# Expert weights of a mixture-of-experts kernel: one piece under way at a time instead of two

## The edit

In `load_raw` the loop issues a piece and then waits. Before, it waited for the landing of the piece ahead of the one just issued, so two were under way. Now it waits for the piece just issued. The semaphore `raw_done_s` is counted up once more for each expert; no engine waits for it. Nothing else differs: sizes, buffers, order and the other waits are the same.

```diff
                     sp.dma_start(raw[part][:, c * CH:(c + 1) * CH], source(m * CH, (m + 1) * CH)).then_inc(raw_s[part][c], 16)
-                    if m:
-                        part, c = divmod(m - 1, n)
-                        sp.wait_ge(raw_s[part][c], e * 16)
-                        sp.sem_inc(raw_done_s, 1)
+                    sp.wait_ge(raw_s[part][c], e * 16)
+                    sp.sem_inc(raw_done_s, 1)
```

## What the kernel has to compute

```python
B, H, S, D = 4, 8, 768, 64          # 3072 tokens of 512
def _moe2_ref(x, w_gate, w_output_gate, w1, w2):   # w1 (8, 512, 1024), w2 (8, 1024, 512)
    logits = x @ w_gate
    e_idx = np.argmax(logits, axis=1)
    ...
    for e in range(E):
        mask = e_idx == e
        h = np.maximum(x[mask] @ w1[e], 0.0)
        ye = h @ w2[e]
        out[mask] = gate_w[mask, None] * eom[mask, e, None] * ye

x = _attn_ref(...)                   # windowed attention, heads put side by side
x = _moe_ref(x, w_in, w_out, g_ln)   # product, softmax gating, layer norm, product
return _moe2_ref(x, w_gate, w_output_gate, w1, w2)
```

## The kernel as it stood

| | |
|---|---|
| median of 3 runs | 701.57 us (700.68 to 702.6) |
| profiled execution | 699.54 us, its span 697.8 us |
| TensorE (PE) busy | 671.7 us, 96% |
| VectorE (DVE) busy | 495.8 us, 71% |
| ScalarE (ACT) busy | 349.5 us, 50% |
| GpSimd (POOL) busy | 235.2 us, 34% |
| loads of `raw_w` | 56 of 512 KB, median 5.2 us from issue to landing |
| first and last start of such a load | 362.8 and 610.4 us |
| PE's share of the chain that ended last | 82% |

### Its profile

How to read it: one execution, slowest core, us unless ns; L and a number is a source line. 1 busy time by engine, 2 the same in 40 slices (tenths; PEclk the granted TensorE clock), 3 DMA queues, 4 the chain that set the end, 5 groups by cost and what they waited for, 6 DMA issues and landing times.

```text
span 697.8 us, 16319 instructions
## 1 busy us (share of the span) xinstructions
PE 671.7 (96%) x5070; PEld 576.9 (83%) x5071; DVE 495.8 (71%) x801; ACT 349.5 (50%) x779; POOL 235.2 (34%) x484
## 2 busy tenths in 40 slices
PE   7788999999999999999999979999999999999997
PEld 6677889989989998998998767888888888788885
DVE  5777888888888888887926547645868676667542
ACT  3564566666665665664535327224544445454220
POOL 3112443464421121111120344444443544345341
PEclk9899999999999999999999999999999999999999
DMA  9916898688577567633236588954989797974431
GB/s 320 321 27 143 226 232 208 193 219 207 164 174 191 144 159 195 145 120 108 57 107 207 164 251 208 247 140 105 253 219 280 190 281 227 242 171 105 103 96 56
DMA packets 69161, 125.73 MB, mean 180 GB/s; under 512 B 10431, under 2 KB 43455, under 8 KB 68993
## 3 DMA queue, kind: packets, MB, share of 16 engines
q1 hardware_dynamic: 43872, 84.62, 44.4%
q0 software_dynamic: 9408, 24.07, 11.7%
q10 hardware_dynamic: 15840, 16.52, 10.9%
HBM read 73.78 MB, written 14.09 MB: 126 GB/s over the span
## 4 chain that ended last, share of the span: by engine, by line
PE 82%; DVE 5%; DMA 4%; issue 3%; ACT 2%; ACTq 1%; SPq 1%; POOL 0%; DVEq 0%; POOLq 0%
PE banks L1448 74%; PE banks L1484 3%; PE banks L1466 2%; DMA r_quads<-r_sb 1%; DMA x_quads<-xs 1%; DMA q_sb<-q_t 1%; ACTq L839 1%; DVE slots_hi_lo L1388 1%; ACT prob L728 1%; DVE hmax L1067 1%; PE banks L1599 1%; DVE uT_lo L1050 1%; DMA u_quads<-u_sb 1%; DMA prob_quads<-prob 0%; ACT uT_hi L776 0%
## 5 line engine op out<-in xcount | busy, mean ns | idle before, releaser
L1448 PE MATMUL banks<-slots_hi_lo,rT_hi 128*128 128x512 f32 x464 | 143.3, 390 | 0.2 <-issue 0.2
L1448 PE MATMUL banks<-slots_hi_lo,xsT_hi 128*128 128x512 f32 x464 | 124.9, 391 | 5.7 <-issue 3.6
L1448 PEld LDWEIGHTS banks<-slots_hi_lo,xsT_hi 128*128 128x128 f32 x464 | 86.5, 188 | 25.7 <-issue 8.0
L1448 PEld LDWEIGHTS banks<-slots_hi_lo,rT_hi 128*128 128x128 f32 x464 | 86.8, 188 | 18.9 <-issue 1.0
L1448 PE MATMUL banks<-slots_hi_lo,rT_lo 128*128 128x512 f32 x232 | 90.3, 389 | 0.0
L1448 PE MATMUL banks<-wout_hi,uT_hi 128*128 128x264 f32 x384 | 81.3, 293 | 2.5 <-DVE probT L1046 1.3
L1448 PE MATMUL banks<-wout_hi,uT_lo 128*128 128x264 f32 x384 | 77.9, 284 | 0.0
L1448 PE MATMUL banks<-wout_lo,uT_hi 128*128 128x264 f32 x384 | 77.9, 284 | 0.0
L648 POOL DMA_DIRECT2D x_quads<-xs x108 | 61.1, 571 | 49.0 <-DMA xs<-x_rows,rows_now 43.6
L1448 PE MATMUL banks<-slots_hi_lo,xsT_lo 128*128 128x512 f32 x232 | 71.5, 389 | 0.0
L1254 DVE TENSOR_TENSOR rT_lo<-banks,rT_hi 128x1024 fp32r<-128x1024 f32 x29 | 35.5, 1225 | 48.0 <-ACT rT_hi L850 45.8
(11 more groups left out here) (183 smaller groups left out, 1230.4 us busy)
## 6 DMA issues: line engine op xcount, KB each, us to landing
raw_w<-experts SPq DMA_DIRECT2D x56, 512.0 KB, 5.2
r_quads<-r_sb ACTq DMA_DIRECT2D x104, 128.0 KB
u_quads<-u_sb SPq DMA_DIRECT2D x88, 128.0 KB, 3.4
v_sb<-v_win SPq DMA_DIRECT2D x24, 384.0 KB, 5.0
k_sb<-k_win SPq DMA_DIRECT2D x22, 384.0 KB, 3.8
prob_quads<-prob SPq DMA_DIRECT2D x63, 128.0 KB, 3.8
x_quads<-xs POOLq DMA_DIRECT2D x108, 64.0 KB
x_rows<-x SPq DMA_DIRECT2D x24, 264.0 KB, 2.1
```

What stands on the lines that cost most here:

```text
L1448: ins = mm(o, lhs, rhs(part, k, n), start=(k == first and lhs is not None and part == 0 and parts == (0, 1)), stop=(k == final and parts = ...
```

## On the chip

New time over old: 1.0046, so close to no change.

With one piece under way at a time the kernel takes 704.17 us (median of 20 runs, 699.46 to 708.6), against 700.63 us for the kernel before in the same series (20 runs, 697.06 to 703.17). The ratio is 1.0046, 95% interval 1.003 to 1.0062. The change costs about 3.5 us. The profiled execution took 701.98 us, its span 700.2 us, 2.4 us longer than before, so it shows a mild case of the loss.

The account below looks back on a forecast made before the run. The prediction took TensorE to bound the kernel where the loads run. From 701.6 us it took about 1 us of the early gap and added about 0.3 us of lateness: 700.9 us, range 697.8 to 704.5 us.

Parts of the forecast that it names:

- That TensorE bounds the stage: Where the loads run, TensorE is busy for all 20.00 us of 520 to 540; the change can win back at most about 5 us.
- That a lone load is quicker: Expert loads: one alone was estimated to take 4.2 us, against 5.2 us beside its neighbour and 3.5 us at best.
- The slack: Loader, last four experts: maybe 2 us further behind with each, but w2 pieces are asked for some 45 us after first load.
- A wait of less than 1 us: TensorE's path, at 5.6 us a piece: no wait for late loads or one under 1 us; about 0.3 us in the sum.
- The interval from one load to the next: SyncE's lone loads: issue about 4.4 us from one to the next, 35 us for an expert instead of some 24.
- The strongest way to the other side: Lone loads take 5 us or more, loader lags 7 us per expert, TensorE stops 1.5 us at each of four: 707 us.
- The gain of 1 us from the early gap: TensorE's gap near the stage's start: about 1 us less, as the tile's small transfers meet one load and not two.

## Review

### Why the prediction was wrong

The forecast was 700.9 us, 0.7 us under the 701.57 us that the kernel before had shown. The kernel became slower by 0.46%, 704.17 against 700.63 us. The time lay inside the stated range, the direction did not: slower by over 0.3% had been given a chance of 0.20.

**The main cause.** With one load under way the loads of the last four experts come at a longer interval than their pieces are used up, and the lateness adds up until TensorE stops at the last expert. A lone load is issued every 4.61 us, and the short experts at the end use one up every 4.1 us (an expert of three tiles lasts about 33 us and has eight pieces). At expert 7 ScalarE waits 5.9 us for two pieces, the relu and the next tile's rows stand behind them in its order, TensorE stops for 3.5 us and then runs at half clock, which costs another 1.8 us. With the lone loads kept for experts 4 to 7 only, the kernel took 705.17 us (ratio to the kernel before 1.0054, 1.0029 to 1.0079), the whole loss. With them kept for experts 1 to 3 only it took 700.34 us (0.9985, 0.9968 to 1.0002). Lone loads of the last expert do no harm when the loader starts them on time: with one load under way for expert 7 alone the kernel took 699.16 us (0.9968, 0.9952 to 0.9983). With one for all but expert 7, where two under way let the loader catch up, ScalarE did not wait at expert 7 and the kernel took 702.37 us (1.0009, 0.9986 to 1.0032). That interval leaves room for a part of the loss, so that both the lateness carried over and the last expert's lone loads are needed rests there on the trace.

**That TensorE bounds the stage: right.** It was busy for all 20.00 us of most stretches before and after, so only gaps, and the clock behind them, could move the time.

**That a lone load is quicker: right.** It landed in 4.2 us at the median, the figure forecast, instead of 5.2 us beside a neighbour.

**The slack: this is the step that failed.** The prediction itself said that the loader might fall 2 us further behind with each of the last four experts. Then it judged the lateness against a fresh 45 us for the eight loads of one expert, 5.6 us a piece, as if each expert began on time. It does so only if the loader had to wait for room before it. With one load under way there is one such wait (12.9 us) in the whole stage, just before the first load of expert 4, at 487.5 us. The fourth w2 piece of expert 7 was wanted at about 628 us. That leaves 140 us for 32 loads, or 4.4 us each, and not 5.6. "A wait of less than 1 us" became 5.9 us on ScalarE and 3.5 us on TensorE.

**The interval from one load to the next: too small.** It was put at 4.4 us and measured 4.61 us. The 0.2 us too much, times 32, is the 6 us that ScalarE waited. Neither error would have done it alone: 4.61 us is well within 5.6 us a piece, and 32 loads at the forecast 4.4 us would just have fitted into the 140 us. The median hid the rest of the interval: in the chain of the 32 loads one took 4.27 us on average, and some 0.34 us passed from a landing to the next issue.

**The strongest way to the other side named the mechanism but not its shape.** It said 707 us: a lag of 7 us or more at each expert and a stop of 1.5 us at each of four. The lag was 8 x (4.61 - 4.1) = 4 us for each expert, and it surfaced as one stop at the end.

**The gain of 1 us from the early gap: did not come.** In the profiled executions the gaps between 380 and 430 us were 2.77 + 0.83 + 0.55 = 4.2 us before and 0.99 + 0.87 + 2.34 + 0.49 = 4.7 us after. The first long gap did shrink, from 2.77 to 0.87 us, and the next one grew from 0.83 to 2.34 us. With lone loads kept for experts 1 to 3 only, a gap of 2.85 us at 430 us stood in their place.

**The clock was not in the sum.** The profiled executions add up: before, the stop at 603 us cost 1.3 us and no clock. After, stop and clock cost 3.5 + 1.8 = 5.3 us. That is 4.0 us more. The early gaps add 0.5 us, and the first stage, which the change does not touch, happened to end 1.8 us sooner (first load at 361.1 instead of 362.8 us). Together that is 2.7 us, close to the 2.4 us between the spans. The clock was lower in the other executions too: the mean granted clock was 0.9923 over the 20 executions of the changed kernel and 0.9943 over 35 of the kernel before. Times 700 us that is about 1.4 us of the 3.5 us lost, an estimate.

The Trainium skill (DMA: Bandwidth & Descriptors, Anatomy of one DMA, given there for the path that GpSimd issues) splits a transfer into a fixed part of about 2 us, mostly the confirmation that the data has landed, and the bytes at 436 GB/s. By it 512 KB would take 2.0 + 1.2 = 3.2 us alone, an estimate. The shortest lone load here took 3.4 us, close to it; the median of 4.2 us lies above it, with other transfers beside it. With two loads under way the fixed part of one can run beside the bytes of the other. SyncE's mean wait of 2.5 us a load before fits that, but no run here isolates it.

### What to carry to other kernels

A stream of transfers is judged over the longest stretch in which it never has to wait for room: compare the interval from issue to issue with the interval at which the pieces are used up, and multiply the difference by all the transfers of that stretch, not by those of one round. When an engine that works in program order also feeds the bottleneck, a late input of low urgency holds up urgent work behind it, so the price is read from what stands next in that engine's order. A shallower queue cost nothing measurable where the loader had room again soon after (here, for experts 1 to 3, or for expert 7 alone), so depth can be chosen by stretch.

### What the runs showed of the hardware

- TensorE's clock fell behind some short stops and not behind others. With one load under way for experts 4 to 7 only, a stop of 2.74 us at 637 us was followed by a granted clock of 0.66 and then 0.50 over two stretches of 2 us. With one for expert 7 alone, a stop of 3.03 us that ended at 408.57 us was followed by 0.64 over 408 to 412 us. A stop of 2.77 us that ended at 408.92 us in the kernel before left the clock at 1.00. Where the clock fell, the product behind the stop took 7.2 us instead of 5.45 us (behind the 2.74 us), and 8.4 us behind a stop of 2.85 us at 430 us with lone loads for experts 1 to 3 only. So a stop of about 3 us costs itself, or itself and another 1.7 to 3.0 us. Executions of one kernel differ in this: of the 20 of the changed kernel the quickest (699.46 us) had a mean granted clock of 0.995 and the slowest (708.6 us) one of 0.988.
- The small moves of a tile can be slow beside the loads, and TensorE can stop for them. In the kernel before, a move of `x_quads` (four of 64 KB) issued around 590 us took 7.27 us in the chain that ended last, and TensorE stopped for 1.32 us behind it. With expert 7's loads alone one at a time, that stop was gone and the kernel took 699.16 us, 0.9968 of the kernel before (0.9952 to 0.9983). That the shorter queue of loads is the reason is not shown. Such moves were slow beside lone loads too: with lone loads for experts 1 to 3 only, one took 6.63 us at 417 us, and the stop of 2.85 us stood behind it.
